# Attention and two feed-forward networks on one core: other chunk widths and row placement, blockwise landing of tokens, GpSimd work in pieces, another order of the lead-in

**Profile.** How to read it: one execution, slowest core, us unless ns; L and a number is a source line. 1 busy time by engine, 2 the same in 40 slices (tenths; PEclk the granted TensorE clock), 3 DMA queues, 4 the chain that set the end, 5 groups by cost and what they waited for, 6 DMA issues and landing times.

```text
span 839.5 us, 12737 instructions
## 1 busy us (share of the span) xinstructions
PE 813.3 (97%) x5372; PEld 694.0 (83%) x5372; DVE 343.6 (41%) x611; ACT 291.4 (35%) x618; POOL 146.1 (17%) x107
## 2 busy tenths in 40 slices
PE   7778998999999999999999999999999999999998
PEld 6556877888888888888998999888888888888897
DVE  4957777656445564443333222233113112202211
ACT  5545645454343443433232344221112111111111
POOL 4733545410122110210000144200000000000000
PEclk8899999999999999999999999999999999999999
DMA  8852621122211222102000433200020020020010
GB/s 164 200 180 79 159 59 45 40 79 59 60 33 49 83 59 59 31 1 96 1 1 0 132 115 112 85 0 1 26 75 1 13 88 0 1 76 0 13 39 26
DMA packets 93477, 49.06 MB, mean 58 GB/s; under 512 B 61164, under 2 KB 86252, under 8 KB 93420
## 3 DMA queue, kind: packets, MB, share of 16 engines
q1 hardware_dynamic: 90740, 47.36, 20.2%
q10 hardware_dynamic: 2680, 0.89, 0.5%
HBM read 38.79 MB, written 9.44 MB: 57 GB/s over the span
## 4 chain that ended last, share of the span: by engine, by line
PE 85%; DVE 9%; ACT 4%; issue 1%; DMA 1%; SPq 0%; DVEq 0%; ACTq 0%
PE bank L650 27%; PE bank L652 26%; PE bank L651 26%; DVE gs L1300 3%; PE bank L771 1%; PE bank L748 1%; DVE lp_a L1210 1%; ACT w L1003 1%; PE bank L697 1%; DMA q_nat_b<-in_q_dram 1%; PE bank L723 1%; PE bank L710 1%; ACT dp_a L964 1%; DVE lp_a L1195 1%; PE bank L737 1%
## 5 line engine op out<-in xcount | busy, mean ns | idle before, releaser
L650 PE MATMUL bank<-xs,w 128*128 128x512 f32 (+3 forms) x680 | 255.2, 375 | 2.0 <-DVE rg L1293 1.5
L651 PE MATMUL bank<-xs,w 128*128 128x512 f32 (+3 forms) x680 | 252.2, 371 | 0.0
L652 PE MATMUL bank<-xs,w 128*128 128x512 f32 (+3 forms) x680 | 252.2, 371 | 0.0
L650 PEld LDWEIGHTS bank<-xs,w 128*128 128x128 f32 x680 | 127.9, 188 | 22.7 <-issue 2.8
L652 PEld LDWEIGHTS bank<-xs,w 128*128 128x128 f32 x680 | 127.9, 188 | 19.3
L651 PEld LDWEIGHTS bank<-xs,w 128*128 128x128 f32 x680 | 128.0, 188 | 18.5
L650 PE MATMUL bank<-gs,w 128*128 128x460 f32 (+1 forms) x320 | 122.0, 381 | 6.6 <-DVE gs L1300 6.6
L1293 DVE SCALAR_TENSOR_TENSOR rg<-rg,bank 128x460 f32<-128x460 f32 (+1 forms) x80 | 50.7, 633 | 174.5 <-ACT rg L1030 174.3
L652 PE MATMUL bank<-gs,w 128*128 128x460 f32 (+1 forms) x320 | 118.8, 371 | 0.0
L651 PE MATMUL bank<-gs,w 128*128 128x460 f32 (+1 forms) x320 | 118.6, 371 | 0.0
L1030 ACT ACTIVATE rg<-bank,half 128x460 f32<-128x460 f32 (+1 forms) x80 | 51.7, 646 | 186.4 <-PE bank L652 174.2
(11 more groups left out here) (200 smaller groups left out, 869.2 us busy)
## 6 DMA issues: line engine op xcount, KB each, us to landing
w_raw<-in_moe_w_out_dram SPq DMA_DIRECT2D x22, 256.0 KB, 4.3
w_raw<-in_moe_w_dram SPq DMA_DIRECT2D x18, 256.0 KB, 3.0
out_dram<-o_sb SPq DMA_DIRECT2D x18, 256.0 KB, 2.0
w_raw<-in_moe_w_in_dram SPq DMA_DIRECT2D x16, 256.0 KB, 3.7
xr<-x_scratch SPq DMA_DIRECT2D x4, 1024.0 KB, 6.3
q_nat_a<-in_q_dram SPq DMA_DIRECT2D x26, 144.0 KB, 3.0
...
```

Source lines behind the costliest of these rows:

```text
L650: mm(dst, w[0], m[0], start=start, stop=False, skip_group_check=True)
L651: mm(dst, w[0], m[1], start=False, stop=False, skip_group_check=True)
L652: return mm(dst, w[1], m[0], start=False, stop=stop, skip_group_check=True)
```

**Starting point.**

| what | value |
|---|---|
| median of 3 runs | 841.81 us (841.18 to 846.93) |
| the profiled execution | 841.3 us, its span 839.5 us |
| TensorE busy | 813.3 us (97%), 5372 matmuls |
| VectorE, ScalarE, GpSimd busy | 343.6, 291.4, 146.1 us |
| chain that ended last, by engine | TensorE 85%, VectorE 9%, ScalarE 4%, issue 1%, DMA 1% |
| DMA | 49.06 MB in 93477 packets, 61164 of them under 512 bytes |

**Reference program.**

```python
# attention, per batch and head; scale = 1/8
q_d, k_d, v_d = means over groups of 4 tokens            # 144 rows each
out_up   = repeat(softmax(scale * q_d @ k_d.T) @ v_d, 4)  # back to 576 tokens
scores   = where(|i - j| < 4, scale * q @ k.T, -1e9)      # local band
out      = out_up + softmax(scores) @ v                   # each softmax: minus max, exp, / (sum + 1e-9)
x = out as (4*576, 8*64) = (2304, 512)
# network 1, w_in (512, 2048), w_out (2048, 512)
h = x @ w_in;  x = (h * clip(h + 3, 0, 6) / 6) @ w_out
# network 2, w1, w2, w3 (512, 768), w_out (768, 512)
out = maximum(maximum(x @ w1, x @ w2), x @ w3) @ w_out
```

**Modification.**

- **Chunks of network 1:** 448, 448, 448, 448 and 512 tokens. The two `xs1` buffers get the widest chunk of their parity (512 and 448), `gs` gets 512, and `xs1`, `gs`, `xs2_0` and `xs2_1` are placed on multiples of 128 bytes, so that all their rows start on one.
- **Landing:** partition r of q and k gets tokens r, 96 + r, 192 + r and so on instead of 6r to 6r + 5. After the turn the tokens stand in order, and the ScalarE copies write one run instead of every sixth element.
- **Constants:** q is scaled by 1/128 and the mask by 1/16, and the exponential of the local scores by 16, so that `max_down` writes the final bias and its multiplication (L1222) goes, with its semaphore. The 1e-9 is added by a sum over pairs, whose second element is set once, in place of TENSOR_SCALAR.
- **GpSimd:** `low_w1` becomes four instructions of 2 of 8 blocks each, `norm_local` and `norm_down` two each.
- **Order:** in every step ScalarE runs `gate_high` ahead of `high_w1`. The lead-in has another order on TensorE, ScalarE, VectorE and GpSimd, with other counts of `keep_warm`. The order of SP is as it was, and so are ScalarE's own loads.
- **Memory:** `down` and `qd` of a pair share their place.

```diff
@@ -116,14 +115,18 @@
     SD = S // FACTOR
     DT = SD // 2
-    SCALE = 1.0 / 8.0
-    NEG = -1.0e9
-    E1 = [0, 460, 922, 1384, 1844, 2304]
+    SCALE = 1.0 / 8.0 / FACTOR ** 2
+    NEG = -1.0e9 / FACTOR ** 2
+    EPS = 1e-9
+    E1 = [0, 448, 896, 1344, 1792, 2304]
     NC1 = len(E1) - 1
-    CH1 = max(b - a for a, b in zip(E1, E1[1:]))
     N1 = [b - a for a, b in zip(E1, E1[1:])]
+    CH1 = [max(N1[i::2]) for i in range(2)]
+    CG = max(CH1)
+    LINE = 128
+    def work(name, shape, dt=F32, line=32):
         size = 4
         for n in shape[1:]:
             size *= n
-        at = end[0]
+        at = -(-end[0] // line) * line
...
-        xs_at[i] = end[0]
-        xs1[i] = work(f"xs1_{i}", [P, 2, KT, CH1], F32R)
-        y[i] = place(xs_at[i], f"y{i}", [P, KT, CH1], F32)
-    gs = work("gs", [P, 2, 2, CH1], F32R)
-    rg = work("rg", [P, CH1])
+        xs_at[i] = -(-end[0] // LINE) * LINE
+        xs1[i] = work(f"xs1_{i}", [P, 2, KT, CH1[i]], F32R, LINE)
+        y[i] = place(xs_at[i], f"y{i}", [P, KT, CH1[i]], F32)
+    gs = work("gs", [P, 2, 2, CG], F32R, LINE)
+    rg = work("rg", [P, CG])
...
-        xs2_0 = work("xs2_0", [P, 2, KT, CH2], F32R)
+        xs2_0 = work("xs2_0", [P, 2, KT, CH2], F32R, LINE)
...
-        xs2_1 = work("xs2_1", [P, 2, KT, CH2], F32R)
+        xs2_1 = work("xs2_1", [P, 2, KT, CH2], F32R, LINE)
...
-        q_v = q.rearrange("b h (r j) d -> b h r j d", j=J)
-        k_v = k.rearrange("b h (r j) d -> b h r j d", j=J)
+        q_v = q.rearrange("b h (j r) d -> b h r j d", j=J)
+        k_v = k.rearrange("b h (j r) d -> b h r j d", j=J)
...
             def low_w1(f, pieces=(0, 1, 2, 3)):
                 pool.wait_ge(s_w1h, f + 1)
-                g.tensor_tensor(w1[:, f, 1], w1_raw[f][:], w1[:, f, 0].bitcast(F32),
-                                ALU.subtract).then_inc(s_w1, 1)
+                for i in pieces:
+                    mine = g.tensor_tensor(w1[:, f, 1, 2 * i:2 * i + 2], w1_raw[f][:, 2 * i:2 * i + 2],
+                                           w1[:, f, 0, 2 * i:2 * i + 2].bitcast(F32), ALU.subtract)
+                if pieces[-1] == 3:
+                    mine.then_inc(s_w1, 1)
...
             norm_local(0)
             norm_down(0)
             sum_v(2)
+            norm_local(1)
             norm_down(1)
+            low_w1(0)
             sum_v(3)
-            norm_local(1)
-            low_w1(0)
             norm_local(2)
+            low_w1(1)
             norm_down(2)
-            low_w1(1)
+            low_w1(2, (0, 1))
             norm_local(3)
             norm_down(3)
-            low_w1(2)
+            low_w1(2, (2, 3))
             for s in range(STEPS):
...
             turn_q(0)
             turn_k(0)
             turn_q(1)
+            scores_local(0)
             turn_k(1)
-            scores_local(0)
+            scores_local(1)
+            scores_down(0)
             turn_q(2)
-            scores_down(0)
-            scores_local(1)
             turn_k(2)
-            keep_warm(6)
+            keep_warm(8)
             scores_down(1)
-            keep_warm(16)
+            keep_warm(8)
             scores_local(2)
             turn_local(0)
+            keep_warm(10)
             turn_down(0)
-            scores_down(2)
+            keep_warm(14)
             values_down(0)
             values_local(0)
-            keep_warm(12)
+            keep_warm(4)
+            scores_down(2)
+            turn_local(1)
+            keep_warm(8)
             turn_q(3)
             turn_k(3)
-            keep_warm(10)
-            turn_local(1)
+            keep_warm(12)
             scores_local(3)
             turn_down(1)
+            keep_warm(8)
+            scores_down(3)
             turn_local(2)
-            scores_down(3)
+            values_down(1)
+            keep_warm(10)
+            values_local(1)
             turn_down(2)
-            values_down(1)
-            values_local(1)
+            keep_warm(10)
+            turn_local(3)
             values_down(2)
-            keep_warm(8)
-            turn_local(3)
             turn_down(3)
             values_local(2)
             values_down(3)
             values_local(3)
-            keep_warm(30)
+            keep_warm(26)
             hidden(0)
...
                 act.wait_ge(s_tqk, 3 * n + 1)
-                fn(to_q[:, 0:5, :], t.ba[:, 0:5 * RQ].rearrange("p (j r) -> p j r", r=RQ),
-                   ACT.Copy, scale=SCALE).then_inc(s_cqk, 1)
+                fn(t.qT[:, 0:5 * RQ], t.ba[:, 0:5 * RQ], ACT.Copy, scale=SCALE).then_inc(s_cqk, 1)
...
-                fn(t.lp[:], t.lp[:], ACT.Exp).then_inc(s_lexp, 1)
+                fn(t.lp[:], t.lp[:], ACT.Exp, scale=float(FACTOR ** 2)).then_inc(s_lexp, 1)
...
-                act.wait_ge(s_dnm, n + 1)
+                act.wait_ge(s_dmax, 2 * n + 2)
                 for h, src in enumerate((t.ba, t.bb)):
                     for i in range(2):
                         at = 2 * h + i
                         mine = fn(t.dp[:, h, i, :], src[0:DT, i * SD:(i + 1) * SD], ACT.Exp,
-                                  bias=t.dnm[:, at:at + 1], scale=1.0 / FACTOR ** 2, accum_out=t.dsum[:, at:at + 1])
+                                  bias=t.dnm[:, at:at + 1], accum_out=t.dsum[:, at, 0:1])
...
             copy_q(1)
             copy_k(1)
             copy_q(2)
+            exp_local(0)
             exp_down(0)
-            exp_local(0)
             copy_k(2)
             exp_down(1)
+            exp_local(1)
             copy_local(0)
             copy_turned(0)
-            exp_local(1)
+            high_w1(0)
             copy_down(0)
-            exp_down(2)
             exp_local(2)
             split_high(0, 0, 0)
-            high_w1(0)
+            copy_local(1)
             copy_q(3)
             copy_k(3)
             high_w1(1)
-            copy_local(1)
+            exp_down(2)
             copy_turned(1)
+            high_w1(2)
+            exp_local(3)
+            copy_down(1)
             copy_local(2)
-            exp_local(3)
+            exp_down(3)
             copy_turned(2)
-            copy_down(1)
-            exp_down(3)
+            split_high(0, 0, 1)
+            copy_local(3)
             copy_down(2)
-            copy_local(3)
-            split_high(0, 0, 1)
             copy_turned(3)
-            high_w1(2)
             copy_down(3)
...
                 if s + 1 < STEPS:
                     gate_relu(s + 1)
                 attend(2 * s)
+                if s + 1 < STEPS:
+                    gate_high(s + 1)
                 if s + 3 < F1:
                     high_w1(s + 3)
-                if s + 1 < STEPS:
-                    gate_high(s + 1)
                 attend(2 * s + 1)
...
-                    vec.tensor_reduce(t.draw[:, 2 * h:2 * h + 2],
+                    vec.tensor_reduce(t.dnm[:, 2 * h:2 * h + 2],
                                       src[0:DT, 0:2 * SD].rearrange("p (t w) -> p t w", w=SD),
                                       AX, ALU.max, negate=True).then_inc(s_dmax, 1)
-                dve.wait_ge(s_dmax, 2 * n + 2)
-                vec.tensor_scalar(t.dnm[:], t.draw[:], 1.0 / FACTOR ** 2, None, ALU.mult).then_inc(s_dnm, 1)
...
-                vec.tensor_reduce(t.lsum[:], t.lp[:].rearrange("p h t w -> p (h t) w"), AX, ALU.add).then_inc(s_lsum, 1)
+                vec.tensor_reduce(t.lsum[:, :, 0], t.lp[:].rearrange("p h t w -> p (h t) w"),
+                                  AX, ALU.add).then_inc(s_lsum, 1)
                 dve.wait_ge(s_lsum, n + 1)
-                vec.tensor_scalar(t.leps[:], t.lsum[:], 1e-9, None, ALU.add).then_inc(s_leps, 1)
+                vec.tensor_reduce(t.leps[:], t.lsum[:], AX, ALU.add).then_inc(s_leps, 1)
...
-                vec.tensor_scalar(t.deps[:], t.dsum[:], 1e-9, None, ALU.add).then_inc(s_deps, 1)
+                vec.tensor_reduce(t.deps[:], t.dsum[:], AX, ALU.add).then_inc(s_deps, 1)
...
             vec.memset(land_a.vb[0:HALO, 0, 0, :], 0.0).then_inc(s_band, 1)
             for t in (work_a, work_b, work_c):
+                vec.memset(t.lsum[:, :, 1], EPS)
+                vec.memset(t.dsum[:, :, 1], EPS)
                 vec.memset(t.kT[:, 0:HALO], 0.0)
                 vec.memset(t.kT[:, HALO + S:], 0.0)
                 mine = vec.memset(t.qT[:, S:], 0.0)
             mine.then_inc(s_zero, 1)
+            dve.wait_ge(s_zero, 1)
             pool_qk(0)
             dve.wait_ge(s_mask, 4)
             mask_local(0)
+            max_local(0)
             pool_qk(1)
-            max_local(0)
+            sub_local(0)
             max_down(0)
             mask_local(1)
-            sub_local(0)
+            inverse_local(0)
+            max_down(1)
             max_local(1)
             inverse_down(0)
-            inverse_local(0)
-            max_down(1)
-            pool_qk(2)
-            mask_local(2)
             sub_local(1)
             inverse_down(1)
+            mask_local(2)
+            inverse_local(1)
             max_local(2)
```

(10 more changed lines are left out.)

41 lines of the change are left out of this document (19 added, 22 removed).

**Effect.** Run time went down by 1.5%.

The changed kernel takes **831.18 us** (median of 4, 830.62 to 832.2) against 842.43 for the kernel before in the same comparison: ratio 0.985, 95% interval 0.9825 to 0.9879. It is faster, as forecast, but 831 lies outside the range of 809 to 825. The profiled execution took 830.62, span 828.80, so 10.7 less than the one before (841.3).

What follows compares the result with a forecast made beforehand. TensorE was taken to bound the kernel for most of the span. 841.3 less 9.2 and 4.0 (pitch), 8.8 (stalls in chunk 0) and 4.0 (lead-in) gave 815.3 us, stated as 815, with a range of 809 to 825.

Steps and rivals of the forecast that it cites:

- Pitch: TensorE matmuls in both networks: rows starting on 128 bytes go faster, 9.2 us less in network 1, 4.0 in network 2.
- Rival (a): Matmuls of both networks: placement costs nothing, so 13.2 us stay and the time is 828.5; chance 10%.
- even chunks of the second network still at 0.2334: Sign of being wrong: 512-column matmuls on xs2_0 keep 0.2334 us each instead of falling to 0.2267.
- Stalls in chunk 0: TensorE's waits in chunk 0: gate_high ahead of high_w1 keeps gate_low from meeting GpSimd's low_w1, 8.8 us less.
- Rival (e): Chunk 0: the gates' order does not keep gate_low from GpSimd, norm_local taking low_w1's place; 824 us, chance 5%.
- Lead-in: Before the first hidden(0): fewer VectorE stalls and shorter ScalarE copies, less a delay on ScalarE, 4.0 us less in all.
- The delay of 3.3 for `high_w1(0)`: Lead-in, ScalarE: high_w1(0), moved ahead, waits for weights until 31.16, making put_x(0) and work behind it 3.3 us late.
- the 6.9 priced for them: Lead-in, VectorE: 6.9 us of stalls behind GpSimd's large instructions go, 5.4 of them by sums over pairs.
- Zeros: Terms costed at nothing, among them shorter steady-state copies, the missing dnm multiplications and blocks of tokens in the landing.
- rival (d): GpSimd: each piece costs what the whole instruction does, w1 takes 9.4 us, 13 steps lose 39; 854 us, chance 3%.

Runs made afterwards that it cites:

- m2_grid: Matmul stream alone, no kernel: row starts in steps of 64 bytes, two places of the weights; 448 columns took 0.2067 us at 128 bytes, 0.2000 at 192.
- a1_x2: The changed kernel with xs2_0 moved 384 bytes up, to 128 bytes past a multiple of 512, where xs2_1 lies: 830.36 us, ratio 0.985 to the kernel before.
- p1_192: The changed kernel with xs1_0, xs1_1 and gs starting 192 instead of 128 bytes past a multiple of 256: 827.22 us, ratio 0.9806 to the kernel before.
- u2_gate: The changed kernel with gate_high behind high_w1 again: 831.82 us, ratio 0.9870 to the kernel before.
- s1_sums: The kernel before, with only leps and deps computed as a TENSOR_REDUCE over pairs: 842.34 us, ratio 0.9980 to the kernel before.
- m1_pitch: Matmul stream alone, no kernel, 48 per case, over row starts, row lengths and widths: 512 columns took 0.227 to 0.233 us, 448 took 0.2000 to 0.2067.

**Why the prediction was wrong.**

**Pitch, -9.2 and -4.0: the step that failed.** The prediction held that every start on a multiple of 128 bytes makes a matmul 0.0067 cheaper, and scaled the aligned 0.2267 in proportion to 0.1983 at 448 columns. I compared two buffers, one on 128 bytes and one not, and read "multiple of 128" as the rule. What the trace had was only that 128 past a multiple of 256 is cheap for 512 columns and 96 is dear. m2_grid shows that the place is relative to the weights' and repeats every 256 bytes, and that the width turns it round: for 448 columns the place that the change chose is the dearest of the table (0.2067 in chunk 3; 0.1983 taken). The proportion was wrong too: 448 columns took 0.2000 at the best place. xs2_0 went from one dear place to another (256 past a multiple of 512, 0.2333). Only the 512 columns of chunk 4 came as forecast, since their rows lay at the weights' place. Measured: -1.1 in network 1 (2.5 less in chunk 0, 1.4 more behind it) and +0.3 in network 2, -0.8 in place of -13.2, or 12.4 of a miss of 15.3 in the profiled executions. Rival (a) gave 828.5, the nearest of all, but its reason, that placement costs nothing, is refuted by a1_x2 and p1_192: it costs 3% of a matmul, and the change did not collect it. The prediction's own list of signs of being wrong has the one that came: "even chunks of the second network still at 0.2334".

**Stalls in chunk 0, -8.8: a third of it came.** `gate_low` waits no longer, 6.6 to 0.2. But in two steps norm_local was behind low_w1's pieces, for 4.5. Rival (e) named that meeting, as a reason for `gate_low` to stay late; it came as a wait of `turn_local` instead. Chunk 0 gained 5.7, of which 2.5 is its matmuls, with 12 fewer columns each; 3.2 is left of the 8.8, the other 5.6 of them missing. The mechanism was half of what I gave: the order of the gates works, but the pieces do the same without it (1.1 of waits for `gate_low` in u2_gate); either is nearly enough. What a wait of 1.9 costs depends besides on whether the clock falls after it: not in the changed kernel's profiled execution, twice in a1_x2's.

**Lead-in, -4.0: the right sign, two wrong sizes; 2.7 more than forecast.** The delay of 3.3 for `high_w1(0)` was not there. I took 31.16, when it ran, for when its weights had landed; that row had no wait, and so bounds the landing only from above. It was 27.01, and VectorE could give that time away. The stalls did come off VectorE, and the lead-in is 6.7 shorter, close to the 6.9 priced for them; but that the two agree is luck. s1_sums shows that the pair sums alone give 1.7 to 2.5: with the rest of the order as before, the next two-source instruction stalls in their place. And the prediction gave TensorE's clock no gain, where 0.85 over 57.2 in the kernel before is worth up to 8.5. The lead-ins go with TensorE's clock: 47.8 to 51.0 in every kernel where its mean was 0.97 to 1.00, 53.0 to 57.2 in those where it was 0.85 to 0.91. Whether the clock or the waits come first there is not shown, and whether the new order or the 36 more keep_warm matmuls hold it up was not tried apart.

**Zeros.** The steady copies, the missing `dnm` and the contiguous landings were not tried apart; ScalarE's busy time fell by 14.6 in the whole span, yet behind chunk 0 the time changed only by the 1.4 and 0.3 that its matmuls account for. The four pieces of a w1 mostly take 2.8 to 2.9 in a row, 3.4 to 3.8 three times, against 3.0 estimated and 2.34 in one, so rival (d) is out.

The 448-column matmuls of chunks 0 to 2 take 0.203 to 0.204 in the mean, with the same buffers that give 0.2067 in chunk 3. The timeline shows that this is a mixture: each run of 12 matmuls goes at about 0.2025 or at 0.2067, the two levels of m1_pitch and m2_grid. In chunks 0 to 2, where matmuls of attention break the stream, 27 of 34, 21 of 32 and 21 of 31 such runs go at the lower one, in chunk 3, where nothing does, 30 of 32 go at the upper. At 192 bytes (p1_192) there is only one level, 0.200. Not settled: what decides between the two levels, and why the lowest and highest pitches are whole multiples of 16 cycles.
